# A fused residual split on GpSimd and a regular order of VectorE work in the last stage of a three-stage kernel

### Which function is being tuned?

```python
# attention with a decayed state, B, H, S, D = 4, 8, 768, 64
for t in range(S):
    state = gamma * state + einsum('bhd,bhe->bhde', k[:, :, t], v[:, :, t])
    y[:, :, t] = scale * einsum('bhd,bhde->bhe', q[:, :, t], state)
x = y as (3072 tokens, 512)
# first feed-forward, d_ff = 2048
h = x @ w_in
x = where(h > 0, h, exp(min(h, 0)) - 1) @ w_out
# second feed-forward, d_ff = 1024
h = x @ w_in2                                    # 3072 x 1024
solu = h * softmax(h)
ln = (solu - mean(solu)) / sqrt(var(solu) + 1e-6) * g_ln
out = ln @ w_out2                                # 3072 x 512
```

### What does the change do?

On GpSimd the lo part of the up product's input, 7 blocks of 128x256, is taken in one instruction instead of seven; the waits on its semaphore count by one instead of seven. On DVE the order in the last stage is made regular. In turn 0 the two sums `u2` and `u3` of pair 2 and the `h` sum behind them stood between the work on tiles 2 and 3; they now come in turn 1, ahead of `normalised_lo(2)`, as in all later turns. In turns 1 to 10 `normalised_lo(t + 1)` goes ahead of `solu_max(t + 2)` instead of behind it. The other operations are the same ones.

```diff
@@ sync: load_x2
-                    sp.wait_ge(x2l_done, 7 * u)
+                    sp.wait_ge(x2l_done, u)
@@ gpsimd: split_x2_lo
-                for o in range(0, 7):
-                    nc.gpsimd.tensor_tensor(x2_lo[u % 2][:, o, :], x2_raw[:, o, :], x2_hi[u % 2][:, o, :].bitcast(f32),
-                                            ALU.subtract).then_inc(x2l_done, 1)
+                nc.gpsimd.tensor_tensor(x2_lo[u % 2], x2_raw, x2_hi[u % 2].bitcast(f32), ALU.subtract).then_inc(x2l_done, 1)
@@ tensor: opening_products
-                pe.wait_ge(x2l_done, 7 * (u + 1))
+                pe.wait_ge(x2l_done, u + 1)
@@ vector, the last stage
-            for p in range(NPAIR - 1):
+            for p in range(NPAIR):
                 t = 2 * p
-                if p > 0:
-                    if p > 1:
+                if 0 < p:
+                    if p < NPAIR - 1:
                         first_sums(p + 1)
-                    normalised_lo(t)
-                    last_sums(p + 1)
-                if p > 0:
+                        normalised_lo(t)
+                        last_sums(p + 1)
+                normalised_lo(t + 1)
+                if p < NPAIR - 1:
                     solu_max(t + 2)
-                    normalised_lo(t + 1)
-                else:
-                    normalised_lo(t + 1)
-                    solu_max(t + 2)
-                solu_max(t + 3)
-                solu_product(t + 2)
-                solu_moments(t + 2)
-                solu_normalise(t + 2)
-                if p == 0:
-
-                    dve.wait_ge(p1_copied, 3)
-                    add(u2[:, :], 2, U2, p1[:, :], Y, P6)
-                solu_product(t + 3)
-                solu_moments(t + 3)
-                if p == 0:
-                    add(u3[:, :], 2, U3, p1[:, :], Y, P7)
-                    dve.wait_ge(h2_summed, sums(2, U3))
-                    add(h2[:, 1, 512:1024], 2, H22, u3[:, :], W, P5)
-                if p == NPAIR - 2:
-                    normalised_lo(NT - 2)
-                solu_normalise(t + 3)
-            normalised_lo(NT - 1)
+                    solu_max(t + 3)
+                    for n in (t + 2, t + 3):
+                        solu_product(n)
+                        solu_moments(n)
+                        if n == NT - 1:
+                            normalised_lo(NT - 2)
+                        solu_normalise(n)
```

### What did one profiled run look like?

How to read it: one execution, slowest core, us unless ns; L and a number is a source line. 1 busy time by engine, 2 the same in 40 slices (tenths; PEclk the granted TensorE clock), 3 DMA queues, 4 the chain that set the end, 5 groups by cost and what they waited for, 6 DMA issues and landing times.

```text
span 889.7 us, 12234 instructions
## 1 busy us (share of the span) xinstructions
PE 880.3 (99%) x4998; PEld 718.4 (81%) x4998; DVE 447.5 (50%) x755; ACT 327.6 (37%) x524; POOL 182.1 (20%) x214
## 2 busy tenths in 40 slices
PE   8999999999999999999999999999999999999998
PEld 6788888888888888888888888888878888888886
DVE  4765433332333333332333233376797777777774
ACT  2654433233333333333333335553243333333332
POOL 4221102110111102110110015330334444444200
PEclk9999999999999999999999999999999999999999
DMA  9901131110301122110310021410211111111001
GB/s 346 407 26 45 48 93 50 48 49 1 122 21 48 48 65 78 48 48 1 97 46 1 1 71 48 144 47 1 71 49 47 48 48 48 48 48 48 24 25 47
DMA packets 34007, 57.81 MB, mean 65 GB/s; under 512 B 2848, under 2 KB 15392, under 8 KB 33952
## 3 DMA queue, kind: packets, MB, share of 16 engines
q1 hardware_dynamic: 33376, 56.70, 18.1%
q10 hardware_dynamic: 576, 0.33, 0.1%
HBM read 44.44 MB, written 12.58 MB: 64 GB/s over the span
## 4 chain that ended last, share of the span: by engine, by line
PE 95%; DVE 3%; issue 1%; DMA 0%; POOL 0%; ACT 0%; POOLq 0%; DVEq 0%; ACTq 0%
PE ps L508 11%; PE ps L512 10%; PE ps L486 10%; PE ps L509 10%; PE ps L487 10%; PE ps L492 10%; PE ps L609 4%; PE ps L611 4%; PE ps L610 4%; PE ps L520 4%; PE ps L522 4%; PE ps L521 4%; PE ps L440 3%; PE ps L471 3%; PE ps L595 2%; PE ps L468 1%
## 5 line engine op out<-in xcount | busy, mean ns | idle before, releaser
L734 DVE TENSOR_TENSOR g_lo<-e,g_hi 128x512 fp32r<-128x512 f32 x96 | 74.3, 774 | 168.3 <-ACT g_hi L967 168.1
L508 PE MATMUL ps<-g_hi,w_hi 128*128 128x512 f32 x384 | 154.0, 401 | 0.0
L486 PE MATMUL ps<-x_hi,w_hi 128*128 128x512 f32 x384 | 149.5, 389 | 0.7 <-ACT x_hi L924 0.7
L512 PE MATMUL ps<-g_lo,w_hi 128*128 128x512 f32 x384 | 149.9, 390 | 0.0
L509 PE MATMUL ps<-g_hi,w_lo 128*128 128x512 f32 x384 | 149.6, 390 | 0.0
L487 PE MATMUL ps<-x_hi,w_lo 128*128 128x512 f32 x384 | 149.4, 389 | 0.0
L967 ACT ACTIVATE g_hi<-e 128x512 fp32r<-128x512 f32 x96 | 60.7, 632 | 201.1 <-PE ps L512 185.2
L727 DVE SCALAR_TENSOR_TENSOR e<-e,ps 128x512 f32<-128x512 f32 x96 | 65.8, 685 | 133.6 <-ACT e L958 133.6
L355 POOL TENSOR_TENSOR tiles<-tiles,q_decay 128x512 f32<-128x512 f32 x23 | 31.1, 1354 | 385.1 <-DMA tiles<-units_dram 379.0
L956 ACT ACTIVATE e<-ps 128x512 f32<-128x512 f32 x96 | 57.3, 597 | 142.7 <-PE ps L492 141.9
L492 PE MATMUL ps<-x_lo,w_hi 128*128 128x512 f32 x384 | 102.6, 389 | 0.0
(11 more groups left out here) (84 smaller groups left out, 1177.0 us busy)
## 6 DMA issues: line engine op xcount, KB each, us to landing
tiles<-units_dram SPq DMA_DIRECT2D x46, 512.0 KB, 4.8
w_raw<-w_dram SPq DMA_DIRECT2D x32, 256.0 KB, 9.5
x_between<-x SPq DMA_DIRECT2D x24, 256.0 KB, 2.7
x_raw<-x_between SPq DMA_DIRECT2D x12, 512.0 KB, 3.6
out_dram<-y_sb SPq DMA_DIRECT2D x24, 256.0 KB, 2.0
w_raw<-w_out_dram SPq DMA_DIRECT2D x4, 512.0 KB, 4.1
w_raw<-w_in_dram SPq DMA_DIRECT2D x4, 512.0 KB, 5.6
tile<-units_dram SPq DMA_DIRECT2D x2, 512.0 KB, 10.5
```

What stands on the lines that cost most here:

```text
L486: nc.tensor.matmul(bank, hi, x_hi[:, j % 2, k, :], start=(k == 0), stop=False)
L508: nc.tensor.matmul(ps[:, 4 + m, :], hi, g_hi[:, f % 2, :], start=(f == 0), stop=False)
L512: last = nc.tensor.matmul(ps[:, 4 + m, :], hi, g_lo[:, f % 2, :], start=False, stop=(f == NF1 - 1))
L734: nc.vector.tensor_tensor(g_lo[:, f % 2, :], e[:, f % 2, :], g_hi[:, f % 2, :].bitcast(f32), ALU.subtract)\
```

### How long did it take before?

| What | Value |
|---|---|
| median of 3 runs | 891.52 us (891.45 to 891.72) |
| the profiled execution | 891.52 us, its span 889.7 us |
| PE (TensorE) busy | 880.3 us, 99% |
| DVE busy | 447.5 us, 50% |
| ACT (ScalarE) busy | 327.6 us, 37% |
| POOL (GpSimd) busy | 182.1 us, 20% |
| share of PE in the chain that ended last | 95% |
| DVE from 700 to 720 us, in the last stage | 16.75 of 20 us |

### What was expected?

The prediction took TensorE to bound the last stage, with hardly any waiting to give back. Its sum was 891.5 + 4.3 - 0.3 + 0.4 = 895.9 us, 8 in 10 between 894.4 and 897.2.

### Faster or slower?

Slower: a run takes 1.0% more time than it did.

| | before | after |
|---|---|---|
| median | 891.49 us (891.18 to 891.72, 4 runs) | 900.77 us (900.52 to 901.19, 4 runs) |
| ratio to before | | 1.0105, 95% interval 1.0088 to 1.0122 |
| span of the profiled execution | 889.7 us | 899.2 us (it took 900.97 us) |
| PE busy | 880.3 us | 882.3 us |
| GpSimd busy | 182.1 us | 171.2 us |

The change costs 9.3 us. GpSimd has 11 us less to do, and the kernel is slower.

The account below looks back on a forecast made before the run.

Parts of the forecast that it names:

- the moved sum opens a gap of 4.3 us: Last stage, pair 2: `u2`, moved behind tile 3's work, ends near 657.2 us; TensorE wanted it at 652.94; 4.3 us stall.
- seven subtractions become one, nothing waits for it, 0 us: GpSimd's seven subtractions become one of the same columns; may save a few tenths off the path, nothing waits: 0.
- 0.3 us of later waits go: Behind the moved `u2`: `u3` follows its product as closely as before, so 0.3 us of TensorE waiting goes.
- split and maximum changed round cost 0.4 us, only at the end: Steady pairs: odd tile's split waits about 0.4 us for ScalarE, free until TensorE's last normalised tile: 0.4 us more.
- The other side: No slowdown: TensorE needs `u2` later than read, earlier split and shorter GpSimd work remove waits: 891 us; same 0.04, faster 0.03.

### Why the prediction fell short

The forecast was 895.9 us (894.4 to 897.2); the kernel took 900.8 us. Slower was right, and so was the place of the loss. The size was not: 4.4 us were forecast, 9.3 us were measured. The step that failed is the 0 us for the fused GpSimd subtraction; what the clock costs behind a gap was not in the sum at all.

**The main cause.** TensorE stands still for 7.9 us at 652.9 us, where the kernel before had no wait. It waits for `u2` of pair 2, the VectorE (DVE) sum that frees PSUM bank Y. Two parts of the change make that gap together. The sum was moved behind all the work on tile 3. And within that work a DVE product of one element per partition took 3.90 us instead of 0.16, because a fused GpSimd subtraction of 3.95 us had begun 0.07 us before it. With the fused subtraction started 1.7 us later and nothing else changed the gap was 4.1 us and the kernel took 897.0 us. With the sums of pair 2 put back, the gap was gone, a wait of 3.4 us for a split held up behind the same product remained, and the kernel took 896.6 us. Each part also costs alone: the new order with seven subtractions took 897.9 us, 6.5 us over before (the product still held for 0.5 us), and the fusion in the old order 895.4 us, 4.0 us over before. Together they cost 9.3 us, less than the sum.

**Step: the moved sum opens a gap of 4.3 us.** Right for the order alone. The gap was 4.13 us in the kernel whose fused subtraction starts later, where no GpSimd instruction met the product. The work that the sum had to wait for was read correctly from the rows: tile 3's product, moments and normalisation, with the sums hidden in it taken out and a bare wait for the reciprocal root put in (0.67 us in the trace, 0.6 in the estimate). That kernel still took 897.0 us and not 895.9, 5.6 us over before instead of 4.4; the slow matmuls, below, are most of what was missing.

**Step: seven subtractions become one, nothing waits for it, 0 us.** This is the step that failed. It asked who waits for the result of the subtraction (TensorE reads it, but never stood for it) and not which engine can't work while it runs. The kernel with the fused subtraction alone took 895.4 us, 4.0 us over before; its profiled span is 3.2 us longer, and TensorE's wait of 3.4 us shows why. On GpSimd itself the fusion did what it seems to: the split takes 4.03 us in the steady turns, where seven took 4.90 us, and 3.95 us where the gap is, where seven took 5.37 us at 655.83 us in the kernel before. All that gain lies off the path.

The hint stood in the trace of before. At 637 us a DVE product of one element met a GpSimd sum and took 0.69 us instead of 0.16 (GpSimd, then DVE):

```profile
637.32 0.74 POOL L375 TENSOR_TENSOR x_raw<-x_raw 128x256 f32<-128x256 f32 x1
...
637.39 0.69 DVE L847 TENSOR_TENSOR stats<-stats 128x1 f32<-128x1 f32 x1
```

It ended within 0.02 us of the GpSimd instruction. A hold that ends with the other engine's instruction grows with that instruction: 0.69 us beside 0.74, 0.67 us beside the first of seven subtractions at 0.72, 3.42 and 3.90 us beside 4.03 and 3.95.

What is held goes by how the DVE instruction reads SBUF. With two tensors in SBUF it was held. Written with one tensor and a per-partition scalar it passed in 0.21 us, but then the 128x1024 normalisation behind it took 3.94 us instead of 0.81, and the kernel took 900.4 us. Sums that read one tensor from SBUF and one from PSUM took 0.69 us when they began inside a fused subtraction, and a 128x1024 maximum (at 621.17 us) its usual 1.22 us. The hold also goes the other way: of seven short subtractions the one that met the normalisation took 1.18 us instead of 0.72. The Trainium skill, SBUF — State Buffer, section "Who interferes with whom", says the same: VectorE and GpSimd share a pair of SBUF ports, one instruction gets it whole, the other "fully blocks", and VectorE instructions with both inputs in SBUF, and those in a mode that takes both ports for one tensor, ask for it. These traces agree, by the 3.90 and the 3.94 us; that the normalisation runs in such a mode is inferred, from its 0.81 us where the two-tensor product of that width takes 1.22 us. In the steady turns the fused subtraction begins behind the normalisation, beside the sums (at 728.41 us, where the normalisation ended at 728.17), and TensorE waits for nothing beside any of the eight from 683 us on.

**Left out: the clock.** The prediction priced a gap as a gap. The granted clock was 1.00 until TensorE stopped, 0.50 from 661 to 665 us, and back near 1.00 from 665 us; 0.50 is 1.2 GHz of 2.4. The work from the first matmul after the gap to the transposes of tile 3 took 7.2 us (660.77 to 667.97), where before it took 6.2 us (652.94 to 659.16) with 0.8 us of waits in it. So the slow matmuls cost about 1.8 us, of which 0.8 took the place of waits. With the gap of 4.1 us the clock also fell, right behind the gap (0.73 from 655 to 660 us, 0.92 from 660 to 665), and the same stretch of work took 6.7 us (657.28 to 664.01), so 1.3 us went to slow matmuls. With the one of 3.4 us it stayed at 1.00 in the profiled execution. The Trainium skill, TensorE: Matmul & The Clock Gate, Part 1, has this gate with the same two levels; the trace shows both, 0.50 and 1.00.

**Step: 0.3 us of later waits go.** More went: the wait of 0.25 us for a split, which the step meant, and also one of 0.53 us for the second sum, which was to stay. Nothing was won by it, as the slow matmuls filled their place.

**Step: split and maximum changed round cost 0.4 us, only at the end.** Right within what can be measured. Alone it gave 892.1 us against 891.7, with an interval that includes no difference. The last wait of TensorE grew from 0.8 to 1.1 us, in this kernel and in after. The turns before absorbed DVE's short waits for ScalarE.

**The sum with measured terms.** A gap of 7.9, plus 1.0 for slow matmuls less the removed waits, plus 0.3 at the end: 9.2 us of 9.3. The gap is 4.1 us of order and 3.7 us of hold (7.87 - 4.13 by the traces). By the times the hold cost 3.8 us (900.8 - 897.0), in which a part of the clock's share is included.

**The other side.** That TensorE's need for the sum might be later than read, so that the time stays at 891 us, did not come: it took bank Y up with no wait at 652.94 us before, and stood from 652.9 us after.

**Open.** Why the normalisation in the one-tensor form ended 0.55 us after the subtraction and not with its full 0.8 us behind it, no run tells. Two medians are further from before than the profiled spans are: by 0.8 us with the fusion in the old order, by 1.3 us with the sums of pair 2 put back. In both, the profiled execution is the fastest one. The runs with the fusion in the old order scatter from 894.67 to 897.56 us, and the slowest of them has a mean granted clock of 0.994 against 0.998 in the other three. So the clock stood lower for longer there, but no trace of that execution was kept, and whether it fell behind the gap of 3.4 us is not shown.

### What carries over to other kernels?

Before a GpSimd instruction is made longer, list what VectorE runs beside it: an instruction with two tensors in SBUF, and a wide one-tensor instruction like the normalisation here (128x1024 in 0.81 us, but not the maximum of that width in 1.22 us), can be held for the rest of the GpSimd instruction. In this kernel seven short subtractions therefore cost the path less than one long one, unless the long one was started beside sums that read PSUM. A special order in the first turn of a pipeline is worth checking against the need times of the engine that bounds: here three sums moved behind the work on one tile made a gap of 4 us. And a gap on TensorE like those here, of 4.1 to 7.9 us, is to be priced with the slower matmuls behind it: 1.3 to 1.8 us, of which 0.5 to 1.0 us was left after the waits that they replaced.

### What did the runs show of the hardware?

- A DVE product of one element per partition took 3.90 us, its median being 0.16 us, when a GpSimd subtraction of 3.95 us had begun 0.07 us before it.
- DVE instructions that did not wait for a running GpSimd subtraction: the sum of an SBUF and a PSUM tensor (0.69 us), the 128x1024 maximum (1.22 us), one-element instructions with one tensor in SBUF (0.15 to 0.21 us). The 128x1024 normalisation with one tensor in SBUF did wait (3.94 us for 0.81).
- The hold went the other way too: a GpSimd subtraction of 256 columns that met the normalisation took 1.18 us, the others 0.72 to 0.74 us.
- On GpSimd one subtraction of 1792 columns took 3.95 to 4.07 us, seven of 256 columns 4.9 to 5.4 us together.
- TensorE's granted clock fell to 0.50 in gaps of 4.8, 7.4 and 7.9 us and right behind one of 4.1 us; in the profiled executions it stayed at 1.00 over one of 3.4 us.
